# A convolution and MLP kernel: the first three units rearranged, with low parts of the weights made on other engines

### Which function is being tuned?

```
w = softmax(weight_gen over its 7 taps)              # 4 x 4096 x 8 heads x 7
x'[s] = sum over k of w[s, head, k] * x[s + k - 6]   # causal, 24 channels a head, 192 in all
h = x' @ w_in        # 16384 x 192 @ 192 x 2048
out = silu(h) @ w_out    # 16384 x 2048 @ 2048 x 192
```

### Which lines change?

The constants below are the places (chunk numbers) at which VectorE and ScalarE put their side work. The low parts of the first twelve of 16 chunks of w_in are now made by TensorE: the identity times the raw weights minus the identity times the rounded ones, in six pieces of 384 columns, each copied out of its bank by ScalarE; the last four stay with VectorE. The low part of w_out, till now a negated copy by ScalarE to which a DMA added the raw weights, is a subtraction on VectorE. The DMA moves of x go one kind at a time (swapped halves, then the remaining channels), each with a semaphore of its own, and those of the low parts of units 0 to 2 are issued by GpSimd. In units 1 and 2 the second product of the unit before stands between the high and the low products of the first pair of chunks. Loads of w_in are in four pieces, spread anew over the queues, and the warming products are fewer and smaller.

```diff
     FIRST_STEPS = 4 * WIDE
-    FIRST_CONV_AFTER = {1: (1,), 3: (2,), 7: (3, 4)}
-    FIRST_TURN, FIRST_ROUND, FIRST_SPLIT = 8, 13, 13
-
-    NEXT_WIDE = 3
-    WIDE_AT_1 = [0, 1, 1, 1, 1, 1, 1, 1] + [0] * 8
-    TURN_1, SPLIT_1 = 8, 10
-    SHIFT_1, EXP_1 = 12, 13
-
-    CONV_AT_T1 = [2, 2, 2, 0, 2, 2, 2, 1] + [0] * 8
-    NEXT_AT_T1 = [0] * 10 + [1, 0, 1, 0, 1, 0]
+    FIRST_CONV_AFTER = {1: (2,), 3: (3, 4)}
+    FIRST_TURN, SPLIT_OUT_AFTER, FIRST_SPLIT = 3, 7, 9
+    ROUND_OUT_AFTER, FIRST_ROUND = 11, 12
+
+    NEXT_WIDE = 2
+    WIDE_AT_1 = [1] * 8 + [0] * 8
+    TURN_1, SPLIT_1 = 7, 10
+    SHIFT_1, EXP_1 = 12, 15
+
+    CONV_AT_T1 = [0, 1, 1, 0, 3, 3, 3, 2] + [0] * 8
+    ROUND_X_T1 = 11
...
+    NEXT_AT_T1 = [0] * 11 + [1, 0, 1, 0, 1]
...
-    LOADS = [(0, 1), (1, 2), (2, 4)]
-    LOAD_OF = [0, 1, 2, 2]
     OUT_HALVES = 2
-    ROUND_OUT_AFTER, SPLIT_OUT_AFTER = 5, 7
-    TOGETHER = 6
-    WARM_PRODUCTS = 20
+    TOGETHER, FIRST_GROUP = 6, 4
+    LOW_COLS = IN_PIECE // 2
+    LOW_PIECE = PIECES - 1
+    WARM_PRODUCTS = 10
+    MOVES = 16 * 2
+    EARLY = 3
...
+        def early_x(unit):
+
+            return (x_low[0], LEFT) if unit == 0 else (x_low[0], RIGHT) if unit == 1 else (x_low[1], WHOLE)
+
+        def low_bank(k):
+
+            bank = (h_bank[0], h_bank[1], *out_a, *out_b)[k]
+            return bank[:, 0:SLOTS * LOW_COLS].rearrange("p (s c) -> p s c", s=SLOTS)
+
+        def low_cols(k):
+            return slice(k * LOW_COLS, (k + 1) * LOW_COLS)
...
+            load_w_in(sp, 0, 0)
             load_w_in(sp, 2, 0)
             sp.dma_start(x_win[0][:, HALO + TD // 2:], x_lanes[:, TD // 2:TD]).then_inc(x_right_loaded, 16)
 
+            load_w_in(sp, 3, 0)
+
             sp.wait_ge(first_high_ready, 1)
-            for r in range(2):
-                swap_half(sp, x_high[0], r, first_high_swapped)
+            swap(sp, x_high[0], LEFT, first_high_swapped)
             sp.wait_ge(first_high_ready, 2)
-            for r in range(2):
-                move_rem(sp, x_high[0], r, first_high_rem_moved)
+            move_rem(sp, x_high[0], LEFT, first_high_rem_moved)
+
+            sp.wait_ge(early_low_rem_moved[0], MOVES)
...
+            def moves(t, half, n, early):
+
+                sp.wait_ge(x_high_ready, 2 * t + 1)
+                swap(sp, x_high[half], n, high_swapped[half])
+                sp.wait_ge(x_high_ready, 2 * t + 2)
+                move_rem(sp, x_high[half], n, high_rem_moved[half])
+                if not early:
+                    sp.wait_ge(x_low_ready, 2 * t + 1)
+                    swap(sp, x_low[half], n, low_swapped[half])
+                    sp.wait_ge(x_low_ready, 2 * t + 2)
+                    move_rem(sp, x_low[half], n, low_rem_moved[half])
...
-            def split_out(n):
-
-                pool.wait_ge(w_out_rounded, 2 * n + 2)
-                pool.dma_start(out_half(w_out_low, n).bitcast(F32), out_half(w_out_raw, n), accum_op=ALU.add
-                               ).then_inc(w_out_split[n], 16)
-
+            nc.gpsimd.memset(identity[:, :], 0.0).then_inc(identity_set, 1)
+            pool.wait_ge(identity_set, 1)
+            nc.gpsimd.affine_select(identity[:, :], identity[:, :], pattern=[[-1, P]], compare_op=ALU.not_equal, fill=1.0,
+                                    base=0, channel_multiplier=1).then_inc(identity_set, 1)
             pool.wait_ge(halo_zeroed, 1)
             for lane in HALO_BY_POOL:
                 load_halo(pool, lane, halo_by_pool)
-            for n in range(len(LOADS)):
+            for n in range(PIECES):
                 load_w_in(pool, n, 1)
             for n in range(OUT_HALVES):
                 load_w_out(n)
 
-            pool.wait_ge(first_low_ready, 1)
-            for r in range(2):
-                swap_half(pool, x_low[0], r, first_low_swapped)
-            pool.wait_ge(first_low_ready, 2)
-            for r in range(2):
-                move_rem(pool, x_low[0], r, first_low_rem_moved)
-            for n in range(OUT_HALVES):
-                split_out(n)
+            for unit in range(EARLY):
+                x, n = early_x(unit)
+                pool.wait_ge(first_low_ready if unit == 0 else x_low_ready, 1 if unit == 0 else 2 * unit - 1)
+                swap(pool, x, n, early_low_swapped[unit])
+                pool.wait_ge(first_low_ready if unit == 0 else x_low_ready, 2 if unit == 0 else 2 * unit)
+                move_rem(pool, x, n, early_low_rem_moved[unit])
...
+            def make_low(k):
+
+                for r in range(2):
+                    pe.wait_ge(w_in_loaded[k // 2][r], 16 * SLOTS)
+                nc.tensor.matmul(low_bank(k), identity[:, :], w_in_raw[:, :, low_cols(k)], start=True, stop=False)
+                pe.wait_ge(w_in_rounded, k // 2 + 1)
+                nc.tensor.matmul(low_bank(k), minus_identity[:, :], w_in_high[:, :, low_cols(k)], start=False, stop=True
+                                 ).then_inc(lows_ready, 1)
...
+                for pairs in (range(0, FIRST_GROUP), range(FIRST_GROUP, TOGETHER)):
+                    if pairs.start == 0:
+                        pe.wait_ge(lows_taken, 2)
+                        clear_banks(h_bank[0:2])
+                        pe.wait_ge(first_high_ready, 1)
+                        for p in pairs:
+                            first_slot(p, 0, False, False)
+                        pe.wait_ge(first_low_ready, 1)
+                        for p in pairs:
+                            first_slot(p, 0, True, False)
+                        for p in pairs:
+                            pe.wait_ge(lows_taken, p + 1)
+                            first_slot(p, 0, False, True)
+                    else:
+                        pe.wait_ge(lows_taken, TOGETHER)
+                        clear_banks(out_b)
+                        for p in pairs:
+                            first_slot(p, 0, False, False)
+                            first_slot(p, 0, True, False)
+                            first_slot(p, 0, False, True)
+                pe.wait_ge(first_high_swapped, MOVES)
                 for p in together:
                     first_slot(p, 1, False, False)
                     first_slot(p, 1, False, True)
-                pe.wait_ge(first_low_swapped, 16 * 2)
+                pe.wait_ge(early_low_swapped[0], MOVES)
                 for p in together:
                     first_slot(p, 1, True, False)
-                pe.wait_ge(first_high_rem_moved, 16 * 2)
+                pe.wait_ge(first_high_rem_moved, MOVES)
                 for p in together:
                     first_slot(p, 2, False, False)
                     first_slot(p, 2, False, True)
                     if p == 0:
-                        pe.wait_ge(first_low_rem_moved, 16 * 2)
+                        pe.wait_ge(early_low_rem_moved[0], MOVES)
                     first_slot(p, 2, True, False)
-                pe.wait_ge(w_in_split, PIECES)
-
+
+                pe.wait_ge(w_in_split, 1)
...
+                pe.wait_ge(w_out_split, 1)
                 for j in range(G_RING):
                     pe.wait_ge(g_low_ready, j + 1)
-                    if j == 0:
-                        pe.wait_ge(w_out_rem_split, 1)
+                    sums_main(j, initial_place(j), LEFT)
+                pe.wait_ge(g_high_ready, 2 * TOGETHER)
+                pe.wait_ge(w_out_rem_split, 1)
+                for j in range(G_RING):
                     sums_rem(j, initial_place(j), LEFT)
-
-                pe.wait_ge(g_high_ready, 2 * TOGETHER)
-                pe.wait_ge(w_out_split[0], 16)
-                for j in range(G_RING):
-                    sums_main(j, initial_place(j), LEFT)
                 pe.wait_ge(w_out_rem_split, OUT_HALVES)
-                pe.wait_ge(w_out_split[1], 16)
+                pe.wait_ge(w_out_split, OUT_HALVES)
...
-                first_pair(unit, 0, half, n, moved, free=CH if n is RIGHT else None)
-                second_pair(before_unit, before_t, 6, before_n, last_part=before_last)
+                high_part(unit, 0, half, n, moved, free=CH if n is RIGHT else None)
+                if unit < EARLY:
+                    second_pair(before_unit, before_t, 6, before_n, last_part=before_last)
+                low_part(unit, 0, half, n, moved)
+                if unit >= EARLY:
+                    second_pair(before_unit, before_t, 6, before_n, last_part=before_last)
...
-            pe.wait_ge(first_steps, 5)
             for _ in range(WARM_PRODUCTS):
-                nc.tensor.matmul(out_b[1][:, :], warm[:, 0:P], warm[:, :], start=True, stop=True)
-            for banks in (h_bank[0:2], h_bank[2:4], out_a):
-                clear_banks(banks)
+                nc.tensor.matmul(h_bank[3][:, 0:2 * D], warm[:, 0:P], warm[:, 0:2 * D], start=True, stop=True)
+                nc.tensor.matmul(h_bank[2][:, 0:D], warm[:, P:2 * P], warm[:, 0:D], start=True, stop=True)
+            clear_banks(h_bank[2:4])
+            pe.wait_ge(identity_set, 2)
+            pe.wait_ge(minus_identity_set, 1)
```

(110 more changed lines are left out.)

68 lines of the change are left out of this document (27 added, 41 removed).

### Where does the old version spend its time?

The page is one execution under the profiler, slowest core; times in us unless marked ns, Lnnn a source line. Parts: engine busy times, 40 slices in busy tenths (PEclk is TensorE's granted clock), DMA queues, the critical chain, the costliest instruction groups (busy, mean ns, idle before and its releaser), DMA issues.

```text
span 1140.1 us, 24799 instructions
## 1 busy us (share of the span) xinstructions
PE 1119.0 (98%) x10060; PEld 1112.4 (98%) x10060; DVE 908.0 (80%) x1310; ACT 654.9 (57%) x1216; POOL 14.0 (1%) x26
## 2 busy tenths in 40 slices
PE   6989999999999999999999999999999999999997
PEld 5889999999999999999999999999999999999997
DVE  7888878788787877879778787887888788787742
ACT  5556546565565656556566465645556565565553
POOL 4000000000000000000000000000000000000000
PEclk9999999999999999999999999999999999999999
DMA  7321222212222111222121222121222112221010
GB/s 210 78 64 57 58 79 71 72 41 54 63 71 79 55 58 52 57 79 71 54 59 49 68 71 79 37 72 41 70 79 71 42 52 57 79 71 43 24 52 15
DMA packets 35094, 72.66 MB, mean 64 GB/s; under 512 B 6160, under 2 KB 9728, under 8 KB 35008
## 3 DMA queue, kind: packets, MB, share of 16 engines
q1 hardware_dynamic: 32928, 67.02, 20.0%
q0 software_dynamic: 1552, 3.73, 1.3%
q10 hardware_dynamic: 528, 0.57, 0.1%
HBM read 24.10 MB, written 12.58 MB: 32 GB/s over the span
## 4 chain that ended last, share of the span: by engine, by line
PE 93%; DVE 2%; SPq 1%; DMA 1%; ACT 1%; issue 0%; POOL 0%
PE h_bank L398 15%; PE h_bank L390 15%; PE h_bank L388 15%; PE out_a L408 10%; PE out_a L412 10%; PE out_a L410 10%; PE out_b L421 10%; PE out_b L423 10%; DMA x_low<-x_low 1%; DMA w_in_raw<-in_w_in_rem 0%; SPq L267 0%; SPq L269 0%; DVE g_low L784 0%; DVE terms L721 0%; SPq L240 0%
## 5 line engine op out<-in xcount | busy, mean ns | idle before, releaser
L561 ACT ACTIVATE g_full<-h_bank 128x512 f32<-128x512 f32 (+1 forms) x512 | 305.2, 596 | 428.6 <-PE h_bank L398 428.6
L784 DVE TENSOR_TENSOR g_low<-g_full,g_high 128x512 fp32r<-128x512 f32 (+1 forms) x512 | 346.2, 677 | 206.3 <-ACT g_high L562 205.2
L388 PE MATMUL h_bank<-x_high,w_in_high 64*128 64x512 f32 (+1 forms) x1536 | 335.3, 383 | 1.7 <-DMA x_high<-x_high 1.7
L390 PE MATMUL h_bank<-x_high,w_in_low 64*128 64x512 f32 (+1 forms) x1536 | 335.2, 383 | 0.0
L562 ACT ACTIVATE g_high<-h_bank 128x512 fp32r<-128x512 f32 (+1 forms) x512 | 306.7, 599 | 0.0
L408 PE MATMUL out_a<-g_high,w_out_high 64*128 64x512 f32 (+1 forms) x1056 | 230.0, 382 | 1.4 <-ACT g_high L580 1.2
L410 PE MATMUL out_a<-g_high,w_out_low 64*128 64x512 f32 (+1 forms) x1056 | 229.7, 382 | 0.0
L412 PE MATMUL out_a<-g_low,w_out_high 64*128 64x512 f32 (+1 forms) x1056 | 229.7, 382 | 0.0
L421 PE MATMUL out_b<-g_high,w_out_rem 64*128 64x512 f32 (+1 forms) x1056 | 229.0, 381 | 0.4 <-DVE g_low L773 0.3
L398 PE MATMUL h_bank<-x_low,w_in_high 64*128 64x512 f32 (+1 forms) x1536 | 227.3, 384 | 1.9 <-DMA x_low<-x_low 1.9
L423 PE MATMUL out_b<-g_low,w_out_rem 64*128 64x512 f32 (+1 forms) x1056 | 228.8, 380 | 0.0
(11 more groups left out here) (77 smaller groups left out, 476.5 us busy)
## 6 DMA issues: line engine op xcount, KB each, us to landing
x_win<-in_x_lanes SPq DMA_DIRECT2D x31, 528.0 KB, 3.7
x_high<-x_high SPq DMA_DIRECT2D x124, 128.0 KB, 2.7
x_low<-x_low SPq DMA_DIRECT2D x124, 128.0 KB, 3.1
out_lanes<-rows_out SPq DMA_DIRECT2D x32, 384.0 KB, 2.3
gen<-in_gen_lanes SPq DMA_DIRECT2D x15, 224.0 KB, 3.7
w_out_raw<-in_w_out_main POOLq DMA_DIRECT2D x2, 512.0 KB, 6.6
w_out_low<-w_out_raw POOLq DMA_DIRECT2D x2, 512.0 KB, 5.4
w_out_rem_raw<-in_w_out_rem POOLq DMA_DIRECT2D x2, 256.0 KB, 7.4
```

The source lines that it names most:

```text
L388: nc.tensor.matmul(h[r], w_in_high[rows, slot, cols], xh[rows, x_slot, n], start=slot == 0, stop=False)
L390: nc.tensor.matmul(h[r], w_in_low[rows, slot, cols], xh[rows, x_slot, n], start=False, stop=False)
L561: nc.scalar.activation(g_full[:, c % G_RING, n], h, ACT.Silu)
L784: nc.vector.tensor_tensor(g_low[:, s, n], g_full[:, s, n], g_high[:, s, n].bitcast(F32), ALU.subtract).then_inc(g_low_ready, 1)
```

### How long did it take before?

| | before |
|---|---|
| time, median of 3 runs | 1142.22 us (1141.73 to 1142.5) |
| the profiled execution: time, span | 1141.89 us, 1140.1 us |
| TensorE busy (span share) | 1119.0 us (98%) |
| VectorE busy | 908.0 us (80%) |
| ScalarE busy | 654.9 us (57%) |
| chain that ended last | TensorE 93%, VectorE 2%, SyncE's queue 1%, DMA 1%, ScalarE 1% |

### What did the forecast say?

TensorE was taken to bound the kernel, fully busy from 140 us on, so only the time before about 76 us could change: -1 -2.5 -3.5 +1 +0.5 = -5.5 us, giving 1136.7 us, range 1132.5 to 1140.5.

### What happened to the run time?

New time over old: 0.9972, so close to no change.

| | before | after |
|---|---|---|
| time, median (range) | 1142.5 us (1141.0 to 1144.4), 17 runs | 1139.23 us (1136.87 to 1140.94), 17 runs |
| ratio after/before, 95% interval | | 0.9972 [0.9965, 0.9979] |
| the profiled execution: time, span | 1141.89 us, 1140.1 us | 1139.33 us, 1137.4 us |
| TensorE busy | 1119.0 us | 1120.5 us |

The account below looks back on a forecast made before the run.

Parts of the forecast that it names:

- the largest term: Change from unit 1 to unit 2: of 3.0 us idle and 1.7 us of clock, 3.5 us were expected back.
- The forecast for unit 0: First unit: 1 and 2.5 us to be won, against 1 us for a later first product and 0.5 us of wait.
- the moves of the low x: First unit: the 0.87 us wait for the low parts' moves shrinks, as VectorE makes them first; about 1 us less.
- ScalarE's negated copy and the clock behind it: First hidden chunks: without the 1.17 us copy, the 1.25 us wait and half clock mostly go; about 2.5 us less.
- a later start: First product: four lifted low parts on ScalarE and a matrix piece asked for later delay it by about 1 us.
- a busier VectorE: Low hidden parts: two new subtractions on VectorE can hold them back, another 0.5 us of wait.
- The slower side: First unit: late third matrix piece, ScalarE stalls 3 us, half clock costs another 4 us; 1144.5 us; chance of slower 0.06.

### Why the time fell, and by less than forecast

The forecast was 1136.7 us (1132.5 to 1140.5), 5.5 us less than before; measured were 1139.23 us, 3.2 us less. The cause in unit 0 was right; the largest term, at the change from unit 1 to unit 2, was not. That the time still lies in the range is in part luck: unit 0 gave more than it was forecast to give.

**The main cause of the gain: how and when the low parts of the two weight matrices are made.** With both made as before and everything else changed, the kernel took 1143.34 us (ratio 1.0007 [0.9997, 1.0018] to the kernel before); with both in their new places 1139.23 us (0.9972 [0.9965, 0.9979]). Undone alone, the second matrix's part gave 1142.11 us and the first's 1141.23 us, so each is worth 2 to 3 us, and together 4. In the profile the gain is unit 0: its first product starts 2.24 us later than before (16.76 against 14.52 us), yet unit 1 starts 3.59 us earlier (35.32 against 38.91 us); in two more traces with the same unit 0 it is 2.6 and 3.1 us earlier. Before, TensorE stood 1.25 us for ScalarE, which was busy with rounding and a negated copy, and then ran with the clock at 0.50 to about 35.4 us. With the second matrix's part put back that wait returned at 1.25 us, and the clock was 0.59 from 32 to 36 us. With it went back ScalarE's negated copy, the DMA that adds the raw weights and the earlier place of the second rounding; no run tells how much each is worth. With the first matrix's part put back, TensorE waited for VectorE instead: 0.28, 0.70 and 1.55 us, and 0.58 us for low parts of x that were split late; in that run it also waited 2.48 us for its first product, since ScalarE stood 3.34 us for a late piece of the matrix.

**The forecast for unit 0 (some 2 us net: 1 from the moves of the low x, 2.5 from ScalarE's negated copy and the clock behind it, less 1.5 for a later start and a busier VectorE) was right in direction and too small.** Net it was 2.6 to 3.6 us in the traces and 4 us in the runs. The terms of the waits held: 0.87 and 1.25 us vanished and the clock stayed full. Left out were the waits for VectorE's low parts of the first matrix, 0.26 and 0.70 us in the kernel before, and charged in full was the late start. That start came 1.5 to 2.2 us later, not 1; in the profile TensorE's queue of warming and identity products ran unbroken from 5.37 to the first product at 16.76 us. But it cost little, because the next thing needed, the swapped copy of x, would not have been there earlier. With four pairs of warming products fewer the start was at 15.19 us, 0.8 to 1.6 us earlier than in the three traces with all ten, the wait for that copy was 1.65 us instead of 0 to 1.04, and the time was 1139.62 us, unchanged. The 0.5 us charged for VectorE's busier low hidden parts were at most 0.3 us: TensorE's wait for them was 0.32 us before, and 0.32 or 0.62 us in those traces.

**The step that failed is the largest term: 3.5 us to be won at the change from unit 1 to unit 2.** It was argued that the high parts would need only their own two kinds of moves, that the low ones had another queue, and that products would fill the gap. Nothing was won: from the first product of unit 1 to the end of the span the kernel before took 1101.2 us and the changed kernel 1102.1 us. With the moves and TensorE's order of units 1 and 2 put back as before, and the weights left changed, the kernel took 1138.57 us (0.996 [0.9948, 0.9972]), not a microsecond more than with them. The products put between are 20 short ones, not the six of the forecast, and last only 1.2 us at full clock. The other queue is no other path: sent beside the low parts, the high ones were in place 7.7 us after their first move was issued, against 5.6 us before (54.86 to 60.45 us) and at most 5.5 us with the moves put back. TensorE's waits there were 1.75 + 1.22 us before and are one of 2.75 us now, 0.2 us less, and the clock was 0.57 from 58 to 62 us, as it had been at half from 63 to 66 us before. The Trainium skill says so in "DMA: Bandwidth & Descriptors", section "Issuing engines are not separate DMA queues": what different engines issue runs on the same 16 DMA engines and interleaves. The traces agree with it: 7.7 us side by side, 5.8 us with the low moves held back until the high ones had landed.

**Nor did another order of the moves win it.** With the low moves held back TensorE's wait for the high part fell to 0.83 us, and waits of 0.94 and 0.98 us for the low ones came in its place; the sum stayed at 2.75 us and the time at 1138.75 us. The likely reading is that x of unit 2 has to arrive earlier with all its eight moves when TensorE does, and that one pair of second products in the gap only chooses which of the moves it waits for. That exponentials and their table load now follow the last chunk was counted as part of this term too. Before, ScalarE rounded the high parts of x as soon as VectorE had turned them (it stood idle 0.61 us for that), and TensorE's waits were for the moves behind, so there was nothing there to win. No run isolates it, but all seven traces with this order (of the changed kernel and of the six runs) took 1099.9 to 1102.1 us from the first product of unit 1 to the end, against 1101.2 us before: a gain of 3.5 us would show there.

**The slower side** (a late third piece of the first matrix, 3 us idle and unit 0 at half clock, 1144.5 us) did not come: ScalarE did start x later (15.28 us, before 14.06), but TensorE was busy with products on zeros and on the identity, and the clock stayed at 1.00 through unit 0. A part of it came in the run with the first matrix's low parts on VectorE, where a late piece held ScalarE for 3.34 us and left TensorE idle for 2.48 us ahead of x; even there the clock stayed at 1.00, and the time was 1141.23 us.

What stays open: in the profile the kernel after is 0.9 us less ahead at its end than when unit 1 starts (2.7 against 3.6 us). TensorE waited 0.79 us at 70.81 us for VectorE's sum, which the run with the moves put back did not show in its profile. Whether that is the 0.7 us between their medians the runs are too few to say.

### What carries over to other kernels?

Follow the race between two traces stage by stage, from the first product to the stretch where the bottleneck is full: it shows at once which stage won and which only passed on what it was given. Here a second queue made the transfers no faster: moves that were needed later, sent at the same time, delayed those needed first (the last took 5.8 instead of 3.9 us), and holding them back only swapped one wait for the other, since the last of them was needed soon. And a wait costs more than its length where the clock falls behind it (here 1.25 us of wait, then 3.4 us at half clock), so take away first the ones followed by a row at half clock.

### What did the runs show of the hardware?

- Gaps of much the same length are sometimes followed by a half clock and sometimes not. After 2.75 us of idle time the changed kernel had a granted clock of 0.57 from 58 to 62 us; with fewer warming products, after 2.30 us at the same place, it was 1.00 (the last row of that run). Nor does a gap in pieces settle it: after 0.83, 0.94 and 0.98 us (low moves held back) the clock stayed at 1.00 to 66 us, after 0.97 and 1.17 us (moves put back) it was 0.50 from 61 to 63 us. It goes with the times: of the changed kernel's 17 runs the nine with a mean clock of 0.997 took 1139.67 us on average, the four with 0.998 took 1138.90 us and the four with 0.999 took 1137.94 us.
- A part of the gain may be the clock itself: the mean granted clock was 0.9958 over 31 runs of the kernel before and 0.9977 over 17 of the kernel after. Over the span of 1140 us the difference of 0.0019 is 2.2 us of full clock, at most, as some of it falls on idle time.
- Subtracting with the identity is slower on TensorE than on VectorE, and still worth it here: a piece of 384 columns took 0.82 us of TensorE (the pieces' products with the negated identity start at 11.76, 12.58 and 13.40 us) and a copy of 0.49 us by ScalarE, where VectorE takes 0.95 us for 768 columns, that is for two such pieces. But TensorE had only warming to do then.
